# A spacer of 160 bytes in place of 128, and tile 3's rows fetched ahead of the first scatter

**Trace summary.** The page is one execution under the profiler, slowest core; times in us unless marked ns, Lnnn a source line. Parts: engine busy times, 40 slices in busy tenths (PEclk is TensorE's granted clock), DMA queues, the critical chain, the costliest instruction groups (busy, mean ns, idle before and its releaser), DMA issues. The chain is left out here.

```text
span 1773.9 us, 30315 instructions
## 1 busy us (share of the span) xinstructions
PE 1728.1 (97%) x9347; PEld 1436.1 (81%) x9348; DVE 1143.6 (64%) x1998; ACT 756.5 (43%) x1744; POOL 458.1 (26%) x580
## 2 busy tenths in 40 slices
PE   7999999999999999999999999999889999999996
PEld 6888888887788888888888888878778888888785
DVE  5888888887777777777777777777523233232322
ACT  5777777775444444444444444333211111111111
POOL 2222222224333232323232323220212121221211
PEclk9999999999999999999999999999899999999999
DMA  4444344444553544444453535332261115113810
GB/s 162 147 139 162 127 158 145 139 137 147 184 185 133 185 139 157 160 157 157 127 192 138 177 137 184 132 98 93 81 230 42 42 44 221 48 37 128 326 35 17
DMA packets 82829, 241.55 MB, mean 136 GB/s; under 512 B 16065, under 2 KB 16450, under 8 KB 77392
## 3 DMA queue, kind: packets, MB, share of 16 engines
q1 hardware_dynamic: 72400, 212.29, 34.5%
q0 software_dynamic: 10368, 28.53, 4.8%
HBM read 144.28 MB, written 98.65 MB: 137 GB/s over the span
## 5 line engine op out<-in xcount | busy, mean ns | idle before, releaser
L933 PE MATMUL ps_y<-weights,g_hi 128*128 128x512 f32 x1152 | 362.6, 396 | 3.1 <-DVE g_lo L1219 3.1
L816 POOL TENSOR_TENSOR e_split<-e_split 128x512 fp32r<-128x512 f32 x128 | 165.1, 1290 | 457.4 <-ACT e_split L1049 457.4
L933 PEld LDWEIGHTS ps_y<-weights,g_hi 128*128 128x128 f32 x1152 | 215.7, 188 | 57.0 <-DVE g_lo L1219 5.7
L1043 ACT ACTIVATE angle<-angle,half_pi 128x512 f32<-128x512 f32 x144 | 104.4, 725 | 297.9 <-DVE angle L1239 297.9
L933 PE MATMUL ps_y<-weights,g_lo 128*128 128x512 f32 x576 | 227.9, 396 | 0.0
L917 PE MATMUL ps_h<-x_hi,weights 128*128 128x512 f32 x640 | 216.2, 399 | 0.2 <-issue 0.2
L1531 PE MATMUL ps_out<-weights,t_hi 128*128 (+1 forms) x624 | 198.4, 399 | 2.0 <-DVE t_lo L1716 2.0
L917 PE MATMUL ps_h<-x_odd,weights 128*128 128x512 f32 x768 | 188.1, 394 | 0.0
L1515 PE MATMUL ps_hid<-weights,r_hi 128*128 (+1 forms) x624 | 171.9, 397 | 4.3 <-DMA weights<-expert_weights_split 2.4
L1227 DVE TENSOR_SCALAR turns<-turns 128x512 f32<-128x512 f32 x144 | 71.6, 498 | 155.6 <-ACT turns L1027 147.5
L917 PEld LDWEIGHTS ps_h<-x_odd,weights 128*128 128x128 f32 x768 | 142.4, 188 | 29.5
(11 more groups left out here) (215 smaller groups left out, 3153.3 us busy)
## 6 DMA issues: line engine op xcount, KB each, us to landing
expert_weights_split<-e_split SPq DMA_DIRECT2D x128, 512.0 KB, 2.6
weights<-expert_weights_split SPq DMA_DIRECT2D x40, 1024.0 KB, 6.3
e_split<-in_moe_w SPq DMA_DIRECT2D x128, 256.0 KB, 2.7
vv<-in_v_pad SPq DMA_DIRECT2D x32, 640.0 KB, 3.9
place<-in_qk_t SPq DMA_DIRECT2D x16, 576.0 KB, 5.8
qk<-in_qk_t SPq DMA_DIRECT2D x16, 576.0 KB, 6.1
x_transposed<-room POOLq DMA_DIRECT2D x32, 288.0 KB, 5.6
x_rows<-place SPq DMA_DIRECT2D x9, 1024.0 KB, 5.0
```

Of the source, the lines that this page charges most:

```text
L816: nc.gpsimd.tensor_tensor(e_split[f % 2][:, 1, :], e_split[f % 2][:, 1, :].bitcast(F32), e_split[f % 2][:, 0, :].bitcast(F32), ALU.subtrac ...
L933: ins = nc.tensor.matmul(ps_y[j][:, :], x, wout_s[:, f, s, :], start=(f == 0 and n == 0), stop=(f == FT - 1 and n == 2))
L1043: nc.scalar.activation(angle[f % 2][:, :], angle[f % 2][:, :], ACT.Sin, bias=half_pi[:, 0:1], scale=-1.0).then_inc(cos_done, 1)
```

**Starting point.**

- time, median of 3 runs: 1774.24 us (1773.69 to 1774.52)
- the profiled execution: time, span: 1775.56 us, 1773.9 us
- mean granted TensorE clock: 0.992
- TensorE busy: 1728.1 us (97%)
- VectorE busy: 1143.6 us (64%)
- ScalarE busy: 756.5 us (43%)
- GpSimd busy: 458.1 us (26%)
- TensorE busy from 545 to 1143 us: 598.0 of 598 us
- VectorE busy in the same stretch: 454.6 us

**Reference program.**

```python
def phi(x):                                # x: 8 x 8 x 576 x 64, w_phi: 64 x 128
    proj = x @ w_phi
    proj = proj - max(abs(proj), axis=-1)
    return concat([exp(proj), exp(-proj)])
kv, z = phi(k).T @ v, sum(phi(k))          # per head
x = (phi(q) @ kv) / (phi(q) @ z + 1e-06)   # 4608 rows of 512

h = x @ w_in                               # 512 -> 2048
x = (h * cos(h)) @ w_out                   # 2048 -> 512

logits = x @ w_gate + modality_bias[modality_id]
e = argmax(logits)                         # one of 8 experts for each row
out = softmax(logits)[e] * (relu(x @ w1[e]) @ w2[e])   # 512 -> 1024 -> 512
```

**Patch.** The spacer `apart` grows from 32 to 40 floats in each partition, from 128 to 160 bytes. GpSimd's body of tile 1 (`t == EARLY - 2`) now waits for the slots and fetches tile 3's rows before it stores tile 0's result, where it did so after it.

```diff
@@ -561,7 +561,7 @@
             biased = sb("biased", [P, BT, NE])
             top4 = sb("top4", [P, BT])
-            apart = sb("apart", [P, 32])
+            apart = sb("apart", [P, 40])
             x_lo = [sb("x_lo0", [P, KD, BLK], F32R), x_odd[:, 1, :, :]]
             x_hi = [sb("x_hi0", [P, KD, BLK], F32R), x_odd[:, 0, :, :]]
@@ -1446,8 +1446,9 @@
                     def body(t, odd, d):
-                        slots_late = isinstance(t, int) and t == EARLY - 2
-                        if t is not None and not slots_late:
+                        if isinstance(t, int) and t == EARLY - 2:
+                            pool.wait_ge(slots_done, 1)
+                        if t is not None:
                             fetch_rows(t + 2, odd)
                         if d is not None:
 ...
                             nc.gpsimd.indirect_dma_start(out, bass.IndirectOffsetOnAxis(ap=store_now[:, 0:1], axis=0),
                                                          result[:, :], None, bounds_check=bound,
                                                          oob_is_err=False).then_inc(stored, 16)
-                        if slots_late:
-                            pool.wait_ge(slots_done, 1)
-                            fetch_rows(t + 2, odd)
```

**Effect.** About level: a run takes 0.46% less time than it did.

The kernel takes 1766.58 us (1765.78 to 1769.57, 6 runs) against 1775.39 us (1773.69 to 1777.72, 6 runs) for the kernel before beside it: ratio 0.9954, 95% interval [0.9943, 0.9966], so 8.8 us less. The forecast was 1756 us, between 1749 and 1766. The sign was right; the size was less than half.

The account below looks back on a forecast made before the run. TensorE was taken to set the pace around both edits. From 1774.2 us, 12.3 for the spacer and 6.8 for the fetch were subtracted, giving 1755.1; the forecast was 1756 us, between 1749 and 1766.

Parts of the forecast that it names:

- That TensorE waits for tile 3's rows behind the scatter, and loses clock by it: Second layer, tile 3: earlier fetch saves 4.2 us idle and 2.4 us of slow products, 6.8 us with the transposes.
- the scatter was not late: Tile 1's GpSimd body: the scatter waits for its result anyway, so fetching first does not delay it; no time counted.
- That 144 groups of output products gain 0.055 us each, 7.9 us: Dense layer: twelve output products run slowly because stationary g and moving weights differ in residue; the spacer saves 7.9 us.
- the weak one: The output groups' 7.9 us in the dense layer; if their pace has another cause, the kernel takes 1763 us.
- That 80 hidden groups of the even blocks gain 0.055 us each, 4.4 us: Five even dense blocks: hidden products stream x_hi0 and x_lo0 at another residue than the weights; aligning them saves 4.4 us.
- That the odd blocks stay as they are: Dense layer's odd blocks: x_odd already lies at the weights' residue, 0.229 us a step, so no hidden-product change was counted.
- the 12.3 for the spacer: Dense layer: 4.4 us from hidden groups of even blocks plus 7.9 us from output groups, 12.3 us together.
- the 6.8 for the fetch: Tile 3's rows issued near 1285.5 us arrive before TensorE asks: wait, slow clock and transposes save 6.8 us.
- The way to the other side: Dense layer: other engines' streams at residue 32 slow all 3456 products by 3 ns, giving 1778 us; slower had chance 0.04.

**Why the prediction was right about the fetch and wrong about the spacer.**

**The main cause** of the 8.8 us is the order of the fetch and the scatter: issued ahead of the scatter, tile 3's rows are there when TensorE asks for them, and its wait of 4.17 us goes, with the slow products behind it. With that alone changed the kernel took 1767.44 us against 1775.06, 7.6 us less (ratio 0.9956). With the spacer alone changed it took 1773.34 us, 1.7 us less (ratio 0.9991, interval up to 1.0001).

**That TensorE waits for tile 3's rows behind the scatter, and loses clock by it: right, in mechanism and size.** 6.8 us were forecast; from tile 2's first product to tile 3's it took 19.30 us before and 12.26 after, 7.04 less. Of these 4.3 us lie ahead of tile 3's transposes (the wait) and 2.7 behind them, where transposes and about twelve products ran at the lower of the clock's two levels, 1.2 GHz (granted clock 0.50 from 1300.5 to 1305.3 us). The wait repeats, what the clock costs behind it less so: in the five further kernels that kept the old order the wait was 4.19 to 4.29 us and the whole stretch 17.97 to 19.38 us, so that the slow products behind the wait cost between 1.3 and 2.7 us. The fetch's gain in this stretch is thus 5.7 to 7.1 us, and that the forecast came so close to 7.04 owes something to the execution that was profiled. The fetch was issued 1.3 us after the slots were ready, and the scatter was not late. Little more is likely to be had here: tile 4 now waits 0.43 us for the weights of a second expert, which the new order does not bring earlier. TensorE's timeline after:

```profile
1311.54 1.20 PE L1513 MATMUL ps_hid<-weights,r_hi 128*128 x4 [0.43 <-DMA weights<-expert_weights_split]
```

**That 144 groups of output products gain 0.055 us each, 7.9 us: wrong, and this is the step that failed.** Their slow pace (0.233 us) was put down to g, the stationary operand, lying at another residue modulo 64 bytes than the weights. With g at the weights' residue twelve output products still take 3.03 us for 13 steps (an even block's 192 took 44.84 us before and 44.76 with the spacer alone), and with g and its neighbours alone moved their pace is 0.233 us as well. The prediction had one comparison for the residue, a hidden group of x_odd against one of x_hi0, where the moving operand differs, and carried it to the stationary operand, for which it had no row with g at the weights' residue. It named this term the weak one and priced its loss (1763 us), but left it in the sum and most of the range. What holds these products at 0.233 us is not known. It is not GpSimd's subtraction for the experts' weights, since with that cut from 512 to 8 columns (1290 to 199 ns) no inner block changed by more than 0.03 us.

**That 80 hidden groups of the even blocks gain 0.055 us each, 4.4 us: right in direction, too large by a factor of two.** The 16 hidden groups of an even block took 45.19 us before and 44.75 with the spacer alone, 0.44 us of the 0.50 us that the block gained (93.98 to 93.48): 0.028 us a group, 2.2 us if all five blocks gain alike. Two things made the term too large. The size was read from one pair of neighbouring groups, 0.2336 and 0.229 us; over a block the paces are 0.2354 (even) and 0.2314 us (odd), since the groups differ among themselves (0.232 to 0.241 us in one even block). And the move closed only a little over half of that distance: the even block's hidden products now take 0.2331 us.

**That the odd blocks stay as they are: not said, but assumed, and wrong.** They became longer, from 93.12 to 93.31 us with the spacer alone. Four of them give back 0.6 us there and 0.8 us in the kernel after, mostly in their output products. Together the dense layer was 1.72 us shorter after, and 1.90 us with the spacer alone, in place of 12.3. Of this 1.3 and 1.5 us lie behind the first block, in blocks that repeat between executions; the rest lies in the first block, which took 91.22 and 90.38 us in two kernels of the old layout.

**Why the residue acts at all is open.** It is no matter of the residue itself: with all tensors at 0 in place of 32 the blocks are the same (93.26 and 93.48 us). Nor is it the moving operand alone. With x_lo0 and x_hi0 alone moved, an even block's hidden products, which stream them, gained 0.34 us, most of the 0.44; but the output products, which do not read them, lost 0.15 us in that block and 0.24 us in an odd one (44.72 to 44.96 us). So the even block gained 0.15 us and the odd one lost 0.26. The other tensors alone gave an even block nothing and cost an odd one 0.11 us; both together gave 0.50 us. That products are slowed by the place of a tensor they don't read may come from other engines' accesses to it; no run isolates this. The Trainium skill, SBUF — State Buffer, section "SBUF: two separate sides", says that inside SBUF's engine side only the ports that VectorE and GpSimd share cause contention and that TensorE never waits on anyone there. That TensorE's pace in the inner blocks stayed the same when GpSimd's busy time fell from 191 to 78 us (545 to 1143 us) agrees with it. That TensorE's pace depends on where tensors lie in a partition is measured here, whatever its cause.

**The sum.** Of the forecast 19.1 us the 12.3 for the spacer became 1.7 to 1.9, and the 6.8 for the fetch 7.0 in the profiled stretch and 7.6 in the total. The way to the other side, in which other engines' streams make all products of the dense layer 3 ns slower, did not come; the odd blocks did become slower, by 0.1 to 0.25 us each, for a cause that is open. The profiled spans differ by 9.7 us, the medians by 8.8: in two places TensorE's clock was at its lower level in one execution and not in the other after the same idle time, for -1.65 us at the gate and +1.63 us at the end. The Trainium skill, TensorE: Matmul & The Clock Gate, section "What's actually happening", says of a kernel's first products that the same kernel runs more or fewer of them at the lower clock from run to run. The two places here lie in the middle and at the end of a kernel, and they vary in the same way: of the last 24 output products none ran slowly in the one execution and about the first eight in the other.

**What to carry to other kernels.**

Look for the DMA issue that stands behind another one's wait in the same queue: where its own inputs are ready earlier, moving it ahead gives the wait and what the clock loses by it, and both can be read from the rows beforehand (6.8 us forecast, 7.6 measured in the total), the clock's part only to a microsecond or so. A difference in pace between two groups that differ in more than one thing prices nothing: average it over all groups of a block, look for a row in which only the operand in question differs, and leave the term out of the centre of the forecast if there is none. Where the layout of tensors matters, expect the parts not to add up: here each half of the move cost time over the inner blocks and only both gained. Take the kinds of product apart before a theory is thrown out: a block's sum hid a gain of 0.34 us behind a loss of 0.15.

**What the runs showed of the hardware that was not expected.**

- Moving tensors by 32 bytes in a partition against the others changes the pace of TensorE's products of fp32r operands by about 1%: 0.2354 to 0.2331 us for the hidden products of an even block. The effect depends on how tensors lie to one another (all at 0 is as good as all at 32), two moves interact (an even block gains 0.15 and 0.0 us by each alone, 0.50 us by both), and products that don't read a moved tensor change too (output products of an odd block, 44.72 to 44.96 us).
- A steady stretch repeats closely between executions: seven inner blocks took 654.56, 654.56 and 654.54 us in three kernels of the old layout, and 653.67 and 653.84 us in two of the new one, while whole times of one kernel differ by whole microseconds. The first block is no such stretch: 91.22 and 90.38 us with the same layout and the same work.
- After the same 2.02 us of idle time the last 24 output products took 5.71 us before and 7.34 us after: the clock stayed up in one execution and fell in the other.
